# A linear-attention and two-MLP kernel: the tree's second level formed token-major on VectorE and GpSimd, from the second tile on

**Profile.** The page is one execution under the profiler, slowest core; times in us unless marked ns, Lnnn a source line. Parts: engine busy times, 40 slices in busy tenths (PEclk is TensorE's granted clock), DMA queues, the critical chain, the costliest instruction groups (busy, mean ns, idle before and its releaser), DMA issues.

```text
span 1003.1 us, 16088 instructions
## 1 busy us (share of the span) xinstructions
PE 984.1 (98%) x5624; PEld 852.2 (85%) x5624; DVE 544.9 (54%) x897; ACT 277.2 (28%) x539; POOL 413.9 (41%) x410
## 2 busy tenths in 40 slices
PE   8799999999999999999999999999999999999998
PEld 6799999988888888888888888888888888888887
DVE  7886889776657667576757666233331212122221
ACT  3534232322241313322141313333321212121211
POOL 8554667464535565464545554222121111111111
PEclk9999999999999999999999999999999999999999
DMA  7624032131120403022120400212201010101000
GB/s 228 214 83 143 27 102 80 48 103 56 51 77 15 131 12 103 23 93 64 46 81 6 153 1 5 95 63 79 79 11 53 21 42 22 42 21 42 23 8 31
DMA packets 35354, 64.62 MB, mean 64 GB/s; under 512 B 4832, under 2 KB 19552, under 8 KB 35296
## 3 DMA queue, kind: packets, MB, share of 16 engines
q1 hardware_dynamic: 29104, 51.59, 16.0%
q10 hardware_dynamic: 6192, 12.32, 4.0%
HBM read 54.46 MB, written 9.44 MB: 64 GB/s over the span
## 4 chain that ended last, share of the span: by engine, by line
PE 90%; DVE 4%; issue 2%; DMA 1%; POOL 1%; ACT 1%; ACTq 0%; DVEq 0%; POOLq 0%; SPq 0%
PE ps_gv L518 12%; PE ps_gv L520 12%; PE ps_gv L519 11%; PE ps_sc L537 10%; PE ps_acc L518 8%; PE ps_acc L520 8%; PE ps_acc L519 8%; PE ps_desk L563 4%; PE ps_sc L520 3%; PE ps_sc L519 3%; PE ps_sc L518 3%; PE ps_desk L558 2%; PE ps_sc L588 1%; DVE A L1090 1%; DVE rB L1066 1%
## 5 line engine op out<-in xcount | busy, mean ns | idle before, releaser
L1321 POOL TENSOR_TENSOR kT<-kT,wT 128x256 f32<-128x256 f32 x164 | 171.9, 1048 | 139.6 <-PE ps_sc L537 93.2
L537 PEld LDWEIGHTS ps_sc<-rB,kT 128*96 128x96 f32 (+4 forms) x1152 | 141.4, 176 | 20.4 <-issue 5.6
L537 PE MATMUL ps_sc<-rB,kT 128*96 128x128 f32 (+4 forms) x1152 | 150.5, 274 | 7.6 <-DVE A L1090 3.7
L1420 POOL TENSOR_TENSOR h_lo<-h2f,h_hi 128x512 fp32r<-128x512 f32 x36 | 46.3, 1286 | 245.9 <-ACT h_hi L1014 245.9
L1294 POOL TENSOR_TENSOR h_lo<-act_h,h_hi 128x512 fp32r<-128x512 f32 (+1 forms) x83 | 105.1, 1266 | 101.7 <-ACT h_hi L812 96.8
L1066 DVE TENSOR_TENSOR rB<-rB,wT 128x512 f32<-128x512 f32 x144 | 115.4, 807 | 54.6 <-PE ps_sc L537 43.3
L1038 DVE TENSOR_TENSOR act_h<-act_h,ps_gv 128x512 f32<-128x512 f32 (+1 forms) x84 | 51.2, 610 | 106.1 <-PE ps_gv L520 103.5
L1090 DVE COPY_PREDICATED A<-mask,ps_sc 126x512 f32<-126x512 uint8 (+4 forms) x120 | 100.2, 835 | 0.0
L812 ACT ACTIVATE h_hi<-act_h 128x512 fp32r<-128x512 f32 (+1 forms) x84 | 48.0, 571 | 180.4 <-DVE act_h L1038 180.1
L808 ACT ACTIVATE act_h<-ps_gv 128x512 f32<-128x512 f32 (+1 forms) x84 | 45.0, 536 | 190.8 <-PE ps_gv L520 190.1
L518 PE MATMUL ps_acc<-h_hi,wo_hi 128*128 128x512 f32 (+1 forms) x252 | 95.9, 381 | 1.6 <-POOL h_lo L1294 1.4
(11 more groups left out here) (159 smaller groups left out, 1878.2 us busy)
## 6 DMA issues: line engine op xcount, KB each, us to landing
kT<-in_k_channels SPq DMA_DIRECT2D x24, 256.0 KB, 3.7
wT<-in_w_channels SPq DMA_DIRECT2D x24, 256.0 KB, 4.2
rB<-in_r_channels SPq DMA_DIRECT2D x44, 128.0 KB, 2.7
kL<-in_k_tokens SPq DMA_DIRECT2D x24, 192.0 KB, 2.4
rL<-in_r_tokens SPq DMA_DIRECT2D x24, 192.0 KB, 2.5
vL<-in_v_tokens SPq DMA_DIRECT2D x24, 192.0 KB, 2.4
x_scratch<-x1s SPq DMA_DIRECT2D x6, 768.0 KB, 4.4
xn<-x_scratch SPq DMA_DIRECT2D x6, 768.0 KB, 4.4
```

Source lines behind the costliest of these rows:

```text
L537: last = mm(ps_sc[lefts, j, q * T:(q + 1) * T], kT[2 * duo + j][:, q, lefts], rights, start=True, stop=True)
L1321: tt(half(kT[b][:, :, :], h, 0), half(kT[b][:, :, :], h, 0), block_decay(b, h, 1), ALU.mult).then_inc(k_scaled, 1)
L1420: tt(h2_lo[:, f, :], h2f[:, f % 2, :], h2_hi[:, f, :].bitcast(F32), ALU.subtract).then_inc(h2_lo_done, 1)
```

**Starting point.**

| | before |
|---|---|
| time, median of 3 runs | 1005.9 us (1005.8 to 1006.62) |
| time of the profiled execution | 1005.02 us |
| its span in the profile | 1003.1 us |
| TensorE matmul busy | 984.1 us (98%) |
| VectorE busy | 544.9 us (54%) |
| GpSimd busy | 413.9 us (41%) |
| ScalarE busy | 277.2 us (28%) |
| chain that ended last: TensorE | 90% |
| granted TensorE clock | full in all of the span's slices |

**Task.**

```python
def _attn_ref(r, k, v, w, u):                 # (4, 8, 768, 48): batch, heads, tokens, head dim
    ...
    for t in range(S):
        kt, vt, rt, wt = (k[:, :, t], v[:, :, t], r[:, :, t], w[:, :, t])
        cur = np.einsum('bhd,bhe->bhde', u[None] * kt, vt)
        y[:, :, t] = np.einsum('bhd,bhde->bhe', rt, state + cur)
        state = wt[:, :, :, None] * state + np.einsum('bhd,bhe->bhde', kt, vt)

def _moe_ref(x, w_gate, w_val, w_out, rms_g):  # 384 -> 1536 -> 384
    rms = np.sqrt(np.mean(x * x, axis=-1, keepdims=True) + 1e-06)
    xn = x / rms * rms_g
    g = xn @ w_gate
    silu = g * (1.0 / (1.0 + np.exp(-g)))
    return (silu * (xn @ w_val)) @ w_out

def _moe2_ref(x, w1, w2, w3, w_out):           # 384 -> 768 -> 384
    return np.maximum(np.maximum(x @ w1, x @ w2), x @ w3) @ w_out
```

**Modification.** From the second tile on (`far(a)`), level 1 has no scores on TensorE and no masked copy on VectorE; r, k and w are still scaled and joined at that level for the levels above. What it gave, the terms of tokens one to three back inside a block of four, is formed token-major. The third token of a block gets its neighbour through two more rows of `k_prev` and `v_prev`. For distances 2 and 3 the sync engine loads shifted k and v, and w in between; GpSimd multiplies k with w (for distance 3 with two w's), and VectorE multiplies with r, sums, multiplies into v and adds to xn (`far_pair`, seven operations a batch, behind levels 1 to 4). `neighbour_term` gets an addition more and moves from behind levels 4 and 5 to behind levels 5 and 6. The tile that staged the first MLP's output (`x1s`) now holds the shifted operands, so that output goes through `xf`, which is `xn` by another name, and is stored earlier; the loads of the sync engine are unrolled over the tiles. The first tile is as before.

```diff
+        def far(a):
+            return not first_tile(a)
+        def far_nth(b, distance):
+            return 2 * b + distance - 1
...
+        far_w, far_w2, far_k2, far_v = [x1s2[:, i * DM:(i + 1) * DM].rearrange("p (h d) -> p h d", d=D) for i in range(4)]
+        FAR_AT = (1, 2, 3, 4)
+        LATER_NEIGHBOURS_AT = (5, 6)
...
@@ sync engine
             def load_k_prev(b, a, free):
                 after(sp, rkp_done, free)
                 sp.dma_start(k_prev[1:P:2, :, :], even_tokens(k, b, a)).then_inc(k_prev_in, 16)
+                if far(a):
+                    load_second_rows(k_prev, k, b, a, k_prev2_in)
...
+            def load_far_w(b, a):
+                sp.wait_ge(far_zeroed, 1)
+                after(sp, far_k_scaled, a - 1, 2 * B, 2 * b)
+                sp.dma_start(far_w[2:P:4, :, :], every_fourth(w, b, a, 1)).then_inc(far_w_in, 16)
+                sp.dma_start(far_w[3:P:4, :, :], every_fourth(w, b, a, 2)).then_inc(far_w_in, 16)
+                sp.dma_start(far_w2[3:P:4, :, :], every_fourth(w, b, a, 1)).then_inc(far_w_in, 16)
+            def load_far(dst, src, b, a, distance, loaded):
+                sp.dma_start(dst[distance:P, :, :], src[b, a * T:(a + 1) * T - distance, :, :]).then_inc(loaded, 16)
...
                     load_v_prev(b, a)
+                    if far(a):
+                        load_second_rows(v_prev[b % 2], v, b, a, v_prev2_in[b % 2])
+                if far(a):
+                    b0, b1 = batches
+                    load_far_w(b0, a)
+                    load_far_k2(b0, a)
+                    load_far_v(b0, a, 2)
+                    for b in batches:
+                        load_far_k3(b, a)
+                    if duo == 0:
+                        store_pass(a - 1)
+                    load_far_w(b1, a)
+                    load_far_k2(b1, a)
+                    load_far_v(b0, a, 3)
+                    load_far_v(b1, a, 2)
+                    load_far_v(b1, a, 3)
                 load_k_prev(batches[1], a, waits[batches[1]][2])
...
@@ TensorE
             def scores(a, duo, level, j):
-                if level == 0:
+                lowest = 2 if far(a) else 1
+                if level < lowest:
                     return
...
@@ ScalarE
-                after(act, x1_stored, n - 1, 16)
+                held = x1s if isinstance(n, int) and n == PASSES - 1 else xf
                 for d in range(KC):
-                    nc.scalar.activation(x1s[:, d, toks], ps_acc[:, d, toks], ACT.Copy).then_inc(x1_copied, 1)
+                    nc.scalar.activation(held[:, d, toks], ps_acc[:, d, toks], ACT.Copy).then_inc(x1_copied, 1)
...
@@ VectorE
             def take_scores(a, duo, level, j):
...
+                if level == 1 and far(a):
...
+                    return
...
             def neighbour_term(a, duo, j):
...
+                if far(a):
+                    after(dve, v_prev2_in[j], a - 1, 16 * DUOS, 16 * (duo + 1))
+                    times_sums(prod_prev[:, :, :], v_prev[j][:, :, :], diag_prev[:, :]).then_inc(prev_term, 1)
+                    after(dve, prev_term, a, B, b + 1)
+                    tt(xn_heads(b), xn_heads(b), prod_prev[:, :, :], ALU.add).then_inc(prev_added, 1)
+                    return
...
+            def far_pair(a, duo, j, distance):
...
+                k_far = far_k2 if distance == 2 else prod[j][:, :, :]
+                tt(prod_prev[:, :, :], rL[j][:, :, :], k_far, ALU.mult).then_inc(far_prod, 1)
...
+                nc.vector.tensor_reduce(diag_prev[:, :], prod_prev[:, :, :], axis=AX.X, op=ALU.add
+                                        ).then_inc(far_summed, 1)
...
+                if distance == 2:
+                    after(dve, xt_full, a, KC, KC)
+                    after(dve, x1_stored, a, 16)
+                    times_sums(xn_heads(b), far_v, diag_prev[:, :]).then_inc(far_term, 1)
+                    return
+                times_sums(prod_prev[:, :, :], far_v, diag_prev[:, :]).then_inc(far_term, 1)
+                after(dve, far_term, a - 1, 2 * B, nth)
+                tt(xn_heads(b), xn_heads(b), prod_prev[:, :, :], ALU.add).then_inc(far_added, 1)
...
-                    if level in NEIGHBOURS_AT:
+                    if far(a):
+                        if level in FAR_AT:
+                            far_pair(a, duo, FAR_AT.index(level) // 2, 2 + FAR_AT.index(level) % 2)
+                        if level in LATER_NEIGHBOURS_AT:
+                            neighbour_term(a, duo, LATER_NEIGHBOURS_AT.index(level))
+                    elif level in NEIGHBOURS_AT:
                         neighbour_term(a, duo, NEIGHBOURS_AT.index(level))
...
@@ GpSimd
+            def scale_far_k2(a, duo, j):
...
+                tt(far_k2, far_k2, far_w, ALU.mult).then_inc(far_k_scaled, 1)
+            def scale_far_k3(a, duo, j):
...
+                tt(far_w2, far_w2, far_w, ALU.mult).then_inc(far_w_joined, 1)
...
+                tt(prod[j][:, :, :], prod[j][:, :, :], far_w2, ALU.mult).then_inc(far_k_scaled, 1)
...
+                    elif far(a) and level < 4:
+                        (scale_far_k2, scale_far_k3)[level % 2](a, duo, level // 2)
```

More of the change, by code:

```diff
@@ L43, with rwkv_moe_kernel @@
 PAD = 64
-def rwkv_moe_kernel(nc, rc, kc, wc, r, k, v, u, g_w1, v_w1, o_w1, rms_g, w1, w2, w3, o_w2, out):
+def rwkv_moe_kernel(nc, rc, kc, wc, r, k, v, w, u, g_w1, v_w1, o_w1, rms_g, w1, w2, w3, o_w2, out):
     B, TILES, _, _, PAIRS, _ = rc.shape
@@ L162, in rwkv_moe_kernel @@
         rkp_done = sem("rkp_done")
+        k_prev2_in = sem("k_prev2_in")
+        v_prev2_in = [sem("v_prev2_in0"), sem("v_prev2_in1")]
+        prev_added = sem("prev_added")
+        far_zeroed = sem("far_zeroed")
+        far_w_in = sem("far_w_in")
+        far_k2_in = sem("far_k2_in")
+        far_k3_in = [sem("far_k3_in0"), sem("far_k3_in1")]
+        far_v_in = sem("far_v_in")
+        far_w_joined = sem("far_w_joined")
+        far_k_scaled = sem("far_k_scaled")
+        far_prod = sem("far_prod")
+        far_summed = sem("far_summed")
+        far_term = sem("far_term")
+        far_added = sem("far_added")
         prev_term = sem("prev_term")
@@ L307, in rwkv_moe_kernel @@
         x1s2 = x1s[:, :, :].rearrange("p a n -> p (a n)")
+        far_w, far_w2, far_k2, far_v = [x1s2[:, i * DM:(i + 1) * DM].rearrange("p (h d) -> p h d", d=D) for i in range(4)]
+        FAR_ROWS = (slice(2, P), slice(3, P))
         stage = [x1s2[:, 0:PIECE], x1s2[:, PIECE:2 * PIECE],
@@ L391, in load_waits @@
                 waits = [[(a - 1) * B + b + 1, a * B + b - 1, a * B + b] for b in range(B)]
-                if not isinstance(a, int):
-                    waits = [[sp.snap(n) for n in ns] for ns in waits]
                 return waits
@@ L411, in load_rk_tokens @@
                 after(sp, rkp_done, free)
+                if far(a):
+                    after(sp, far_prod, a - 1, 2 * B, 2 * (b - 1))
                 load(rL, r)
@@ L426, in load_k_prev, with every_fourth, load_second_rows, load_far_k2 @@
                 sp.dma_start(k_prev[1:P:2, :, :], even_tokens(k, b, a)).then_inc(k_prev_in, 16)
+                if far(a):
+                    load_second_rows(k_prev, k, b, a, k_prev2_in)
+            def every_fourth(src, b, a, first):
+                return src[b, bass.ds(a * T, T), :, :].rearrange("(n four) h d -> four n h d", four=4)[first]
+            def load_second_rows(dst, src, b, a, loaded):
+                sp.dma_start(dst[2:P:4, :, :], every_fourth(src, b, a, 1)).then_inc(loaded, 16)
+            def load_far_w(b, a):
[6 more added lines that the diff above has]
+                sp.dma_start(dst[distance:P, :, :], src[b, a * T:(a + 1) * T - distance, :, :]).then_inc(loaded, 16)
+            def load_far_k2(b, a):
+                after(sp, far_prod, a - 1, 2 * B, 2 * b - 1)
+                load_far(far_k2, k, b, a, 2, far_k2_in)
+            def load_far_k3(b, a):
+                after(sp, own_added, a, B, b - 1)
+                load_far(prod[b % 2], k, b, a, 3, far_k3_in[b % 2])
+            def load_far_v(b, a, distance):
+                after(sp, far_term, a - 1, 2 * B, far_nth(b, distance) - 1)
+                load_far(far_v, v, b, a, distance, far_v_in)
             def load_duo(waits, duo, a):
@@ L446, in load_duo, with store_pass @@
                     load_v_prev(b, a)
-                load_k_prev(batches[1], a, waits[batches[1]][2])
-            def store_x1(m, copied):
-                after(sp, x1_copied, copied)
-                sp.dma_start(x1_dram[m], x1s[:, :, :]).then_inc(x1_stored, 16)
+                    if far(a):
[14 more added lines that the diff above has]
+                    load_far_v(b1, a, 3)
+                load_k_prev(batches[1], a, waits[batches[1]][2])
+            def store_pass(n):
+                after(sp, x1_copied, n + 1, KC)
+                toks = tokens(n)[0]
+                held = x1s if n == PASSES - 1 else xf
+                sp.dma_start(x1_dram[max(n - 1, 0)][:, :, toks], held[:, :, toks]).then_inc(x1_stored, 16)
```

(93 more changed lines are left out.)

**After the run.** Slower: a run takes 8.5% more time than it did.

The change made the kernel slower: 1093.62 us (median of 4, 1089.86 to 1099.77) beside 1006.26 us. The ratio is 1.0853, 95% interval 1.082 to 1.0885; that is 87 us more, where 12 us less had been forecast. The profiled execution took 1093.83 us.

What follows compares the result with a forecast made beforehand. TensorE was taken to bound the kernel, busy 99.59 of 100 us at full clock. From 1005.9 us, 23 of removed work came off and 11 of new waits were added: 994 us, 8 times in 10 between 983 and 1007.

Steps and rivals of the forecast that it cites:

- the new waits of TensorE: In the ten changed duos, TensorE was to wait 1.1 us more a duo for other engines, 11 us in all.
- TensorE loses about 23 us of work, worth its full length where it is the bound: Tiles two to six: two groups of eight score matmuls a duo go, 2.31 us from first start to next MLP matmul.
- VectorE gets 7.8 us a duo more, at 0.65 us an operation: In each changed duo: 16 new operations of 128x384 add 10.4 us; two masked copies of 1.32 us go.
- GpSimd gets six multiplications a duo and still has room: In changed duos: GpSimd, busy 57.61 of 100 us before, was to take six more multiplications and still have room.
- The average fits: VectorE goes from 72% to some 84%: Changed duos: VectorE's added work was to fit on average, but not evenly, its busy share rising from about 72% to 84%.
- Ten duos of some 58 us: Tiles two to six: ten duos change, each taken as some 58 us before and under 56 after.
- The second neighbour term ahead of the tail costs TensorE part of 1.1 us a duo: Right ahead of the tail: the moved term leaves under a microsecond to spare before TensorE's y; within 1.1 us a duo.
- The strongest way to the other side was 1013 us: VectorE, slowed by GpSimd to about 1 us an operation, lags every level; tail waits 3 us a duo; slower: chance 0.19.

**Why the prediction was wrong.**

The main cause of the 87 us: the change made TensorE wait for VectorE in the attention, behind the levels and in the tail (the end of a duo, where y is added). Three parts of it did that, and all three end in VectorE's time: VectorE's far operations, GpSimd's far multiplications with their loads, and the neighbour term moved to right ahead of the tail. With VectorE's far operations cut to an eighth the kernel took 1052.7 us (41 less than 1093.6); with GpSimd's far multiplications cut to an eighth 1053.3 (40 less); without these and the shifted loads 1036.6 (57 less); with VectorE's and GpSimd's shares and the loads cut together 1023.0 (71 less); and with the neighbour terms also back behind levels 4 and 5 997.5, below the kernel before. The savings do not add up in any order (41 and 57 against 71), which fits two engines that stand in one another's way.

In the forecast's sum the term that failed is the new waits of TensorE, 1.1 us a duo and 11 us in all: TensorE's idle time grew by 64.5 us (from 19.0 to 83.5), 6.4 a duo. A second term was not in the sum, which had TensorE at full clock: the mean granted clock fell to 0.964, and the changed kernel's 5464 matmuls kept TensorE busy 1008.6 us, where the same ones took 968.7, at 0.996, with all three parts cut or moved back: 39.9 us more. These and the 64.5, less the 15.4 us that the shorter list saves (984.1 to 968.7), are the 89 us by which the span grew. The 39.9 us are TensorE's busy time, not a loss that is shown to be the clock's own: where VectorE is late anyway, a faster matmul only waits longer.

- *TensorE loses about 23 us of work, worth its full length where it is the bound.* Right in kind. With all three parts cut or moved back, the third tile takes 108.2 us instead of 111.8 and TensorE is busy all of it; the third to sixth tiles together are 16 us shorter. That is 4.0 us a tile where 4.6 had been counted. The gain was there, and was overrun.
- *VectorE gets 7.8 us a duo more, at 0.65 us an operation.* Mis-sized: it got 122.6 / 10 = 12.3 us a duo. In the third tile the 16 new operations of a duo took 0.83 us each. The price of an operation beside GpSimd (up to 1.46 us) stood in the trace of before, and was averaged away as an exception. In the third tile the far addition of xn took 0.81 us on average and the neighbour's 1.05; the doublings of w of 128x64 went from 0.28 to 1.07, while a few other operations got shorter (the addition of the token's own term from 1.01 to 0.56).
- *GpSimd gets six multiplications a duo and still has room.* This step failed outright. Its busy share was no measure of room, because its instructions hold up VectorE's: with its far multiplications cut to an eighth, GpSimd was busy 48 us less, VectorE 39 us less with the same operations, and the kernel was 40 us faster. The Trainium skill, "SBUF — State Buffer", section "SBUF: two separate sides", states that a GpSimd operation that reads SBUF and a VectorE operation with two SBUF inputs hold a shared port pair in turn, each for its whole instruction. The trace agrees: a VectorE multiplication of 128x48 took 0.19 us with GpSimd idle and 1.02 us behind a GpSimd instruction, while the sum with one operand took 0.20 us in both cases.
- *The average fits: VectorE goes from 72% to some 84%.* The sum itself was off: 72% of 58 us is 41.8 us, and with 7.8 more in under 56 us that is over 88%. The share came out at 87.8% between 300 and 400 us, but it says little of the place where the work went. Between its first masked copies of levels 2 and 5 VectorE had been idle 6.3 of 18.3 us in a duo of the fourth tile and 1.1 of 12.2 in one of the second; afterwards it was idle 0.7 of 20.8 us in one of the third. In the fourth tile it then worked from 361.65 to 370.4 us with gaps of no more than 0.2 us, and TensorE waited up to 4.1 us for the next masked copy, 45 us in all.
- *Ten duos of some 58 us.* Two of them are not like that. In the second tile a duo took 40 us, and VectorE was busy 71 of the tile's 80 us; that tile grew by 34 us. With the change from the third tile on the kernel took 1058.6 us, 35 less.
- *The second neighbour term ahead of the tail costs TensorE part of 1.1 us a duo.* Right place, too small. Moving the terms back, with the other two parts cut, gave 25 us, 2.5 a duo: 10 us of TensorE's idle time (its wait for the addition of y, 15.5 us in the ten duos, is gone, and others grew), and 15 us of busy time, for behind the wait a matmul could take 0.63 us instead of 0.40.
- *The strongest way to the other side was 1013 us.* It named the mechanism (VectorE slowed to 1 us an operation, late at every level), but priced it only in the tail, at 3 us a duo. The levels and the second tile were left out of its sum.

TensorE's lower clock remains a rival for part of the loss. In the tail it is seen at work, with 15 of the 25 us. In the levels it is open: with matmuls that nobody reads put into those waits the clock rose from 0.964 to 0.978 and the time did not fall (1101.2 us), but the added matmuls outlasted the waits, and the two tiles in which the clock rose were 5.1 and 2.5 us shorter. It is also open what of the 17 us between the kernel with GpSimd's multiplications cut to an eighth (1053.3) and the one without them and the loads (1036.6) is GpSimd's waiting (in the changed kernel it waits 21.5 us, seven times, for the shifted k between 180 and 690 us) and what comes from elsewhere.

**What to carry to other kernels.**

Work that is taken from a full engine has to be priced where it lands: stage by stage, against the idle time between two events that the full engine waits for, not against a mean share of busy time. VectorE operations with two operands in SBUF and GpSimd's instructions were nearly one queue here (48 us of GpSimd's work cost VectorE 39): add the two durations, and take the long rows of the profile as the price where both engines work. A wait of TensorE can cost more than its length: here, in the tail, 10 us of waits came with 15 us of slower matmuls. And look at each kind of tile: the shortest one, where the helping engine is already near full, can carry two fifths of the loss.

**What the runs showed of the hardware.**

In the rows shown, a VectorE multiplication or addition with both operands in SBUF that met a running GpSimd instruction ended just behind it, however small it was itself: 128x48 elements took 1.02 us instead of 0.19. A sum with one operand was not held (0.20 us beside GpSimd and alone). Cutting the far operations to an eighth in size therefore saved far less than seven eighths of their time: summed over their groups in the third tile they fell from 22.4 to 12.3 us.

TensorE's granted clock fell behind some of its waits, short ones among them. In the run without the shifted loads and GpSimd's far multiplications, and with VectorE's far operations cut to an eighth, four stretches of the second tile (PE, PEld, DVE, ACT, POOL, clock, DMA):

```profile
136.00:142.00 6.00, 3.97 (x30) 3.81 (x30) 5.52 (x12) 0.82 (x3) 3.15 (x4) 0.87 0.61 187
142.00:148.00 6.00, 6.00 (x30) 6.00 (x30) 2.73 (x6) 0.65 (x2) 0.00 (x0) 0.50 0.28 81
148.00:154.00 6.00, 6.00 (x43) 6.00 (x43) 2.73 (x5) 2.47 (x7) 2.37 (x3) 0.78 0.18 50
154.00:160.00 6.00, 4.34 (x37) 4.14 (x37) 5.97 (x9) 0.72 (x2) 4.43 (x6) 1.00 0.10 28
```

TensorE was busy 3.97 of 6 us in the first of them, with one wait of 2.03 us for the addition of y, then ran at 0.50, which is 1.2 GHz, through 6 busy microseconds, and was back at 2.4 GHz by 154 us. The Trainium skill, "TensorE: Matmul & The Clock Gate", Part 1, has idleness as what lowers the clock to half; these rows agree. Not every wait had that effect: of the ten for the addition of y in this run, of 1.2 to 2.0 us each, five were followed by a stretch at the lower clock.
